# First transfers reordered on one queue, and five quarters of a weight product ahead of the first scores

### What is the reference?

```python
def _attn_ref(q, k, v, f):                 # (4, 8, 576, 64) each, f (4, 8, 576)
    scores = np.matmul(q, k.transpose(0, 1, 3, 2)) / np.sqrt(64)
    cum = np.cumsum(np.log(np.clip(f, 0.0001, 1.0)), axis=-1)
    scores = scores + cum[:, :, :, None] - cum[:, :, None, :]   # causal mask, then softmax
    ...
    return np.matmul(attn, v)
def _moe_ref(x, w1, w2, w3, w_out):        # 2304 tokens, 512 -> 1024 -> 1024 -> 512
    return ((x @ w1) * (x @ w2) @ w3) @ w_out
def _moe2_ref(x, w_gate, w_val, w_out, rms_g):   # 512 -> 1536 -> 512
    xn = x / np.sqrt(np.mean(x * x, axis=-1, keepdims=True) + 1e-06) * rms_g
    g, val = xn @ w_gate, xn @ w_val
    return (g / (1 + np.exp(-g)) * val) @ w_out
# output: _moe2_ref(_moe_ref(attention as 2304 x 512))
```

### What was edited?

All weight transfers that the first row tile of w3 @ w_out needs go on SyncE's queue in the order of use, `w_out` in eight row blocks of 256 KB with a semaphore each, the first tile of w3 in three parts (128, 128 and 256 KB). Head 0's q and k (608 KB) move from ScalarE's queue to SyncE's, behind row block 5 of `w_out`; v of the first pair (320 KB) and head 1 (608 KB) are issued behind the decay rows of head 1. Five quarters are done ahead of the first scores, two each in slots 0 and 1, and 23 in slots 2 to 22. GpSimd prepares v of the first pair ahead of head 1's k.

```diff
     def w34_pieces(s):
-        if s < 0:
-            return range(3)
-        return range(3 + s * 29 // B_SLOT, 3 + (s + 1) * 29 // B_SLOT) if s < B_SLOT else range(0)
+        def done(s):
+            return (0, 5, 7, 9)[s + 2] if s < 2 else 9 + (s - 1) * 23 // (B_SLOT - 2)
+
+        return range(done(s - 1), done(s)) if s < B_SLOT else range(0)
...
-            def load_wout(i):
-                sp.dma_start(wout[:, 2 * i:2 * i + 2, :],
-                             w_out[2 * i * P:(2 * i + 2) * P, :].rearrange("(i p) n -> p i n", p=P)).then_inc(wout_in[i], 16)
+            def load_wout(fb):
+                sp.dma_start(wout[:, fb, :], w_out[fb * P:(fb + 1) * P, :]).then_inc(wout_in[fb], 16)
...
             sp.dma_start(first[:, 0:2 * P], w3t[0, :, 0:2 * P]).then_inc(w3_first, 16)
-            sp.dma_start(wout[:, 0, :], w_out[0:P, :]).then_inc(wout_first, 16)
-            sp.dma_start(wout[:, 1, :], w_out[P:2 * P, :]).then_inc(wout_in[0], 16)
-            sp.dma_start(first[:, 2 * P:FT * P], w3t[0, :, 2 * P:FT * P]).then_inc(w3_in[0], 16)
+            load_wout(0)
             load_wout(1)
+            sp.dma_start(first[:, 2 * P:4 * P], w3t[0, :, 2 * P:4 * P]).then_inc(w3_second, 16)
             load_wout(2)
-            load_qk(1)
-            load_v(0)
+            load_wout(3)
+            sp.dma_start(first[:, 4 * P:FT * P], w3t[0, :, 4 * P:FT * P]).then_inc(w3_in[0], 16)
+            load_wout(4)
+            load_wout(5)
+            load_qk(0)
+            load_wout(6)
+            load_wout(7)
+            load_w3(1)
 
             sp.wait_ge(padded, 4)
             for part in range(2):
                 sp.wait_ge(parted, part + 1)
                 sp.dma_start(kb[64 + part:65 + part, 1, :].bitcast(F32),
                              cum_parts[1:2, part, :].bitcast(F32)).then_inc(cum_in[1], 16)
-            load_wout(3)
-            load_w3(1)
+            load_v(0)
+            load_qk(1)
+            load_w3(2)
...
-                if s < FT - 2:
-                    load_w3(s + 2)
+                if s < FT - 3:
+                    load_w3(s + 3)
...
             head_k(0)
             head_k_lo(0)
+            pair_v(0)
             head_k(1)
-            pair_v(0)
...
-                if n == 0 and quarter == 1:
-                    pe.wait_ge(w3_in[0], 16)
+                if n == 0 and quarter in (1, 2):
+                    pe.wait_ge(w3_second if quarter == 1 else w3_in[0], 16)
                 for fb in range(2 * quarter, 2 * quarter + 2):
-                    if n == 0 and fb == 0:
-                        pe.wait_ge(wout_first, 16)
-                    elif n == 0 and (fb == 1 or fb % 2 == 0):
-                        pe.wait_ge(wout_in[fb // 2], 16)
+                    if n == 0:
+                        pe.wait_ge(wout_in[fb], 16)
...
             act.dma_start(cum[:, 0, :], f).then_inc(f_in, 16)
-            act.dma_start(qk_raw[:, 0, :], qk[0]).then_inc(qk_in[0], 16)
```

More of the change, by code:

```diff
@@ L195, in fused_kernel @@
         o_ps, o_copied, x_part, x_ready = sem("o_ps"), sem("o_copied"), sem("x_part"), sem("x_ready")
-        wout_first = sem("wout_first")
-        wout_in = [sem(f"wout_in{i}") for i in range(4)]
-        w3_first = sem("w3_first")
+        wout_in = [sem(f"wout_in{i}") for i in range(FT)]
+        w3_first, w3_second = sem("w3_first"), sem("w3_second")
         w3_in = [sem(f"w3_in{i}") for i in range(FT)]
```

### Where does the old version spend its time?

One profiled execution on the slowest core, in us unless ns is written; L12 is line 12 of the kernel. 1 busy time (PEld: TensorE's weight loads), 2 busy tenths in 40 slices (PEclk: granted clock), 3 DMA queues, 4 the chain that ended last, 5 costly groups with the idle time before them and its releaser, 6 DMA issues.

```text
span 995.9 us, 17195 instructions
## 1 busy us (share of the span) xinstructions
PE 983.2 (99%) x6442; PEld 915.9 (92%) x6442; DVE 478.1 (48%) x1196; ACT 418.9 (42%) x1017; POOL 236.9 (24%) x312
## 2 busy tenths in 40 slices
PE   7999999999999999999999999999999999999998
PEld 3676899999999999999999999999999999999997
DVE  6788876676767776536566542112112212212211
ACT  4577766566665666533345433113112112112111
POOL 7568665444444344153000000000000000000000
PEclk9999999999999999999999999999999999999999
DMA  8543412222222221021013201001001001001001
GB/s 318 166 147 100 155 61 76 77 77 76 71 77 77 77 57 34 1 86 43 1 57 114 85 1 33 1 1 32 0 0 32 0 0 32 0 0 32 0 0 32
DMA packets 26377, 55.46 MB, mean 56 GB/s; under 512 B 2636, under 2 KB 11980, under 8 KB 26312
## 3 DMA queue, kind: packets, MB, share of 16 engines
q1 hardware_dynamic: 26056, 53.91, 16.9%
q10 hardware_dynamic: 256, 0.70, 0.2%
HBM read 45.30 MB, written 4.87 MB: 50 GB/s over the span
## 4 chain that ended last, share of the span: by engine, by line
PE 97%; DVE 1%; DMA 1%; ACT 0%; issue 0%; SPq 0%; DVEq 0%
PE ps L643 30%; PE ps L576 20%; PE ps L653 15%; PE ps L591 10%; PE ps L555 5%; PE ps L511 4%; PE ps L497 4%; PE ps L537 4%; PE ps L489 2%; PE ps L527 2%; DMA wout<-w_out 0%; PE ps L609 0%; DMA cum<-f 0%; DVE xs L952 0%; DVE us L1006 0%; DVE cum L1030 0%
## 5 line engine op out<-in xcount | busy, mean ns | idle before, releaser
L643 PE MATMUL ps<-xc,wtile 128*128 128x384 f32 x1728 | 311.1, 336 | 0.0
L643 PEld LDWEIGHTS ps<-xc,wtile 128*128 128x128 f32 x1728 | 301.6, 188 | 5.1
L576 PE MATMUL ps<-xs,wtile 128*128 128x256 f32 x1728 | 226.5, 283 | 0.0
L576 PEld LDWEIGHTS ps<-xs,wtile 128*128 128x128 f32 x1728 | 213.1, 189 | 1.5 <-DVE xs L952 0.2
L1072 DVE TENSOR_TENSOR prod_c<-ps,prod_c 128x384 f32<-128x384 f32 x72 | 40.2, 558 | 293.3 <-PE ps L643 293.3
L653 PE MATMUL ps<-wod,uc 128*128 128x512 f32 x648 | 160.7, 393 | 0.0
L653 PEld LDWEIGHTS ps<-wod,uc 128*128 128x128 f32 x648 | 120.5, 188 | 23.6 <-DVE uc L1075 1.3
L405 POOL TENSOR_SCALAR probs<-probs,row_inv 128x128 f32<-128x128 f32 (+2 forms) x144 | 82.0, 581 | 194.5 <-DVE row_inv L912 194.5
L591 PE MATMUL ps<-us,w 128*128 128x256 f32 x864 | 115.6, 283 | 0.9 <-DVE us L1006 0.9
L694 ACT ACTIVATE probs<-probs,row_min 128x128 f32<-128x128 f32 (+2 forms) x144 | 84.0, 584 | 67.1 <-DVE row_min L902 66.2
L846 ACT ACTIVATE prod_c<-ps 128x384 f32<-128x384 f32 x72 | 35.4, 492 | 180.1 <-PE ps L643 180.1
(11 more groups left out here) (80 smaller groups left out, 1009.7 us busy)
## 6 DMA issues: line engine op xcount, KB each, us to landing
qk_raw<-qk SPq DMA_DIRECT2D x31, 608.0 KB, 4.1
w_raw<-w_gv SPq DMA_DIRECT2D x12, 512.0 KB, 3.4
v_raw<-v_l SPq DMA_DIRECT2D x16, 320.0 KB, 4.3
out<-act_T SPq DMA_DIRECT2D x18, 256.0 KB, 2.7
kb<-ka SPq DMA_DIRECT2D x30, 144.0 KB, 2.3
w_raw<-w SPq DMA_DIRECT2D x8, 512.0 KB, 5.0
w3T<-w3t SPq DMA_DIRECT2D x7, 512.0 KB, 6.0
wo_raw<-wo SPq DMA_DIRECT2D x12, 256.0 KB, 2.6
```

Source lines behind the costliest of these rows:

```text
L576: mm = pe.matmul(ps[:, up_bank(n), j * CB:(j + 1) * CB], up_w(t, a, j, kt), xs[:, c % 2, b, kt, :], start=(kt == 0 and x == 0), stop=(kt = ...
L643: mm = pe.matmul(ps[:, slot + j, 0:CC], up_w(t, a, j, kt), xc[:, b, kt, :], start=(kt == 0 and x == 0), stop=(kt == KT - 1 and x == 2))
```

### What were the times without the change?

| | |
|---|---|
| time, median of 3 runs (lowest to highest) | 996.83 us (996.69 to 999.61) |
| the profiled execution's own time; its span | 997.72 us; 995.9 us |
| TensorE (PE) busy | 983.2 us, 99% |
| VectorE (DVE), ScalarE (ACT), GpSimd (POOL) busy | 48%, 42%, 24% |
| chain that ended last: PE's share | 97% |
| granted TensorE clock, mean | 1.00 |

### What was predicted before the run?

TensorE was taken to bound the kernel: 3.1 us less lost before the first scores, about 0.6 us given back at the first transposes, so 2.5 us saved from 996.83 us: 994.3 us, range 992.0 to 996.9.

### Faster or slower?

About level: a run takes 0.29% more time than it did.

The changed kernel takes 1000.93 us, median of 6 runs (1000.65 to 1001.68), against 998.18 us (996.69 to 999.61) for 6 runs of the kernel before: a ratio of 1.0029, 95% interval 1.0019 to 1.0040. The forecast was 994.3 us: 2.5 us saved at the start, counted from the 996.83 us that the first three runs of the kernel before gave.

A forecast was written before the change was run, and what follows sets the result against it.

The forecast's parts named there:

- The start: Before the first scores, TensorE would lose 6.6 us instead of 9.7 us, 3.1 us less than in the kernel before.
- Head 0: Head 0's q and k, behind 2,048 KB of weights, would land 1.6 us earlier, at about 10.8 us.
- w3's second tile: This weight transfer would land 1.1 us later, at about 13.5 us, so the fifth quarter could end at 15.2 us.
- the first scores: Needing head 0's casts and decay rows, they would start near 15.2 us, with 8.6 us of TensorE work done.
- the wait of the first transposes: GpSimd would normalise the first probabilities near 21 to 22.5 us, so the first transposes would wait about 0.6 us.
- only TensorE time lost before that, or new gaps made later, can move the end: From 15.4 us on, TensorE was said to have work nearly without a gap, and so to bound the kernel.
- The other side: With four fewer filler quarters later, softmax work no longer hides: 0.3 us in 21 slots, 6.3 us, 1000.6 us; slower 0.07.

### Why was the prediction wrong?

**Main cause.** The quarters of w3 @ w_out (1.72 us of TensorE each) are filler: TensorE does them in each slot of the attention between scores, transposes and the product with v, while the other engines do the softmax. The change took four of them (6.9 us) out of slots 2 to 23 and did them earlier, but these slots became only 1.95 us shorter, 92.95 us instead of 94.90: at that length TensorE waits for the softmax work of the other engines. Slot 2 starts 4.96 us later, since 6.9 us of quarters now stand in front of it and only 1.9 us were saved there; 4.96 - 1.95 = 3.0 us, which is what the trace shows at slot 24 and within 0.3 us what the runs measured (1000.93 against 998.18 us). Three runs point to it. With three quarters computed twice, 5.2 us of work added where filler had been taken away cost 1.9 us. With one or with two quarters moved in front of the waits, the waits there went and others opened; five kernels with 23 quarters in these slots (the change and four variants), with slot 2 anywhere from 24.99 to 28.62 us, all took 92.4 to 93.0 us for these slots.

**The start: right.** Head 0 was forecast for 10.8 us and its cast began at 11.04; w3's second tile 13.5 against 13.7; the first scores 15.2 against 15.28; the saving there 3.1 us against 2.83 when slot 1 began; the wait of the first transposes 0.6 against 0.73 us. Net of that wait 2.5 us were forecast, and 1.9 us were left when slot 2 began. Bytes in the order of their queue, at the rate that the trace before showed (401 GB/s; 384 were measured), were enough for this.

**The step that failed: "only TensorE time lost before that, or new gaps made later, can move the end", with no new gap in the sum behind slot 1.** The prediction said that TensorE bounds the kernel, put new gaps at nothing in its sum and so counted each filler quarter as 1.72 us of work that could be moved at its full price. But the quarters ran beside work that takes nearly as long: before the change these slots took 94.9 us, and in the five kernels with four quarters fewer 92.4 to 93.0 us. 6.9 us were taken out and 4.9 us came back, 3.7 us of it as idle time of TensorE. A TensorE that is busy all the time does not tell how close the next engine is: VectorE had 75.1 us of work in the 95 us from 20 to 115 us, and those 79% gave no sign of it; that its work comes in a chain with ScalarE and GpSimd is the likely reason, not a shown one.

**The other side: its mechanism was right, and it had no share in the sum.** The prediction named as its strongest rival that with four quarters fewer the softmax work no longer hides, 0.3 us in each of 21 slots, 1000.6 us, and gave a kernel slower by over 0.3% a chance of 0.07; measured were 0.29%. The runs show 4.9 us instead of 6.3, and not evenly: 0.7, 1.1 and 1.8 us in front of the scores of slots 7, 12 and 17, where VectorE prepares the next head's q ahead of the row minima, and the rest in smaller steps. That 1000.6 us lies so near to 1000.93 us is partly luck: it was counted from 996.83 us, and six runs of the kernel before gave 998.18 us.

**Not the cause.** Late transfers of v and of head 1 as a lag that VectorE drags along: with the old transfers and the new spread of the quarters alone, slots 7, 12 and 17 lost 0.70, 1.05 and 1.78 us, as in the change; with the new transfers and the old spread nothing was lost behind slot 3 (7.74 us behind the kernel before at slot 3, 7.73 us at slot 24). Nor the place of the quarters in itself: moving them moved the waits. Nor TensorE's clock: it was 1.00 over these slots before and after.

**Left open.** Which link of the softmax chain sets the pace was not isolated; the waits were ended by VectorE's row minima, by GpSimd's probabilities and, at the end, by VectorE's operands for the MLP. Part of the chain is VectorE's own steps being stretched beside GpSimd: in front of slot 17, the longest wait, the step for the next head's q takes 2.00 us beside a GpSimd operation, where it took 0.83 us at 96.57 us in the same trace. The change did not make this: the steps for q in front of slots 7, 12 and 17 took 1.30, 1.76 and 2.00 us in the kernel before and 1.46, 2.06 and 2.00 us after, 0.5 us more in all where 3.6 us were lost. What these slots would take without the stretch was not run. Rows of the changed kernel:

```profile
84.05 1.42 POOL L390 TENSOR_TENSOR ka<-qk_raw,ka 64x576 fp32r<-64x576 f32 x1
84.14 2.00 DVE L885 SCALAR_TENSOR_TENSOR qb<-qk_raw,qa 64x640 fp32r<-64x640 f32 x1
...
87.38 0.37 PE L495 MATMUL ps<-ka,qa 128*128 128x288 f32 x1 [1.59 <-DVE row_min L905]
```

No run brought slot 2 earlier with 23 quarters in the later slots: sending v and head 1 earlier delayed the two decay rows of head 0, and slot 2 began at 25.17 us. That an earlier slot 2 would bring the end forward by as much is argued from the equal lengths above, not shown.

### What carries over to other kernels?

Taking filler work out of the gaps of a pipeline saves time only down to the pipeline's own pace: before moving some of it forward, ask how long the slots would take without it, and count the time saved there as the smaller of the filler and the distance to that pace. A wait that opens behind such a move is not mended by placing the filler better if the sum of waits stays: compare the length of the whole stretch over the variants. To learn how near the pace is, add work that changes nothing (a product computed twice): what it costs below its own time was waiting.

### What did the runs show of the hardware?

An operation of VectorE can take many times its length beside GpSimd. In the changed kernel the addition on 128x2 sums took 0.16 us in the median and 1.14 us beside a GpSimd operation, and ended as that one did (82.84 and 82.81 us):

```profile
79.11 0.17 DVE L913 TENSOR_SCALAR row_inv<-row_sum 128x2 f32<-128x2 f32 x1 [0.55 <-ACT probs L698]
...
81.52 1.29 POOL L416 TENSOR_TENSOR wtile<-w_raw,wtile 128x512 fp32r<-128x512 f32 x1
...
81.70 1.14 DVE L913 TENSOR_SCALAR row_inv<-row_sum 128x2 f32<-128x2 f32 x1
```

The Trainium skill, "SBUF — State Buffer", section "SBUF: two separate sides", says that VectorE and GpSimd share a pair of ports which one of them holds for a whole instruction while the other is blocked, where VectorE's operation runs in a two-port mode or has two inputs in SBUF (then only against a GpSimd operation that reads SBUF). These rows, with 1.14 us instead of 0.17 and the same end, agree with it; the mode of the addition is not in the trace. How much of the pace of slots 2 to 23 comes from this was not measured.

TensorE's clock fell after waits at the start: in the run with the old spread and the new transfers TensorE had 0.91 us of work from 20 to 25 us, and from 25 to 32 us the granted clock was 0.60 on average, so for the most part at the lower of its two levels, 1.2 and 2.4 GHz; a quarter of the weight product took 3.57 us there instead of 1.88, and slot 2 took 6.64 us there, and 4.03 us in the kernel before. A 2.2 KB transfer can be late behind bulk ones: with 928 KB more queued on SyncE's queue, a decay row issued on ScalarE's took 4.77 us to land, and the first scores waited 0.94 us for it; without those 928 KB the scores started at 15.28 us and did not wait for it.
